# Pooling the attention values along an axis of one tensor, and the last 16 pooled keys of two pairs on VectorE

**Trace summary.** One profiled execution on the slowest core, in us unless ns is written; L12 is line 12 of the kernel. 1 busy time (PEld: TensorE's weight loads), 2 busy tenths in 40 slices (PEclk: granted clock), 3 DMA queues, 4 the chain that ended last, 5 costly groups with the idle time before them and its releaser, 6 DMA issues.

```text
span 857.7 us, 16743 instructions
## 1 busy us (share of the span) xinstructions
PE 840.1 (98%) x6136; PEld 713.9 (83%) x6136; DVE 551.2 (64%) x802; ACT 502.1 (59%) x895; POOL 202.5 (24%) x280
## 2 busy tenths in 40 slices
PE   8999899999999999999999999999999999999998
PEld 4777678788888888888888998999999998999997
DVE  6878977999999999999986553243233234234222
ACT  4778777889988898889885442232223223223222
POOL 8768874921010041520000002002002002001000
PEclk9999999999999999999999999999999999999999
DMA  9787666278477367431003002102202201200000
GB/s 282 209 263 222 204 241 239 82 262 301 159 265 287 142 217 224 136 89 38 26 29 72 12 1 81 31 1 75 35 0 69 39 3 41 61 7 21 17 1 37
DMA packets 69759, 96.98 MB, mean 113 GB/s; under 512 B 37587, under 2 KB 48817, under 8 KB 65593
## 3 DMA queue, kind: packets, MB, share of 16 engines
q1 hardware_dynamic: 59641, 48.22, 19.8%
q0 software_dynamic: 9872, 47.53, 15.7%
q10 hardware_dynamic: 176, 0.31, 0.1%
HBM read 73.30 MB, written 18.81 MB: 107 GB/s over the span
## 4 chain that ended last, share of the span: by engine, by line
PE 92%; POOL 3%; issue 2%; DVE 2%; ACT 1%; POOLq 0%; DVEq 0%; ACTq 0%
PE banks L1121 77%; PE banks L1183 2%; PE banks L1040 2%; PE banks L899 1%; PE banks L1019 1%; PE banks L1128 1%; PE banks L980 1%; PE banks L868 1%; PE banks L1009 1%; PE banks L907 1%; PE banks L1103 1%; DVE elo L1876 1%; PE banks L989 1%; POOL pin L621 1%; POOL xs L654 1%
## 5 line engine op out<-in xcount | busy, mean ns | idle before, releaser
L1876 DVE TENSOR_TENSOR elo<-wslot,ehi 128x1024 fp32r<-128x1024 f32 x196 | 237.1, 1225 | 18.9 <-ACT ehi L1430 12.3
L1430 ACT ACTIVATE ehi<-wslot 128x1024 fp32r (+1 forms) x196 | 205.9, 1059 | 18.7 <-PE banks L1121 17.7
L1977 DVE SCALAR_TENSOR_TENSOR fg<-fraw 128x384 f32<-128x384 f32 x96 | 53.6, 558 | 212.2 <-ACT fraw L1554 211.7
L1554 ACT ACTIVATE fraw<-banks 128x384 f32<-128x384 f32 x96 | 47.2, 492 | 227.5 <-PE banks L1121 227.5
L1121 PE MATMUL banks<-zhi,winhi 128*128 (+1 forms) x384 | 129.6, 338 | 0.2 <-DVE winlo L1894 0.2
L1121 PE MATMUL banks<-zhi,winlo 128*128 (+1 forms) x384 | 129.5, 337 | 0.0
L1121 PE MATMUL banks<-zlo,winhi 128*128 (+1 forms) x384 | 129.0, 336 | 0.0
L1121 PE MATMUL banks<-wouthi,flo 128*128 128x512 f32 x288 | 114.0, 396 | 0.0
L1121 PE MATMUL banks<-woutlo,fhi 128*128 128x512 f32 x288 | 113.7, 395 | 0.0
L1121 PE MATMUL banks<-wouthi,fhi 128*128 128x512 f32 x288 | 112.1, 389 | 0.5 <-issue 0.3
L849 POOL DMA_INDIRECT out_x<-o_sb,row_tok x15 | 14.6, 976 | 311.7 <-ACT o_sb L1545 308.6
(11 more groups left out here) (236 smaller groups left out, 1423.3 us busy)
## 6 DMA issues: line engine op xcount, KB each, us to landing
wslot<-in_w POOLq DMA_DIRECT2D x24, 1024.0 KB, 7.0
wslot<-in_w SPq DMA_DIRECT2D x8, 1024.0 KB, 7.7
xr<-xs SPq DMA_DIRECT2D x25, 272.0 KB, 2.7
ys<-y_sb SPq DMA_DIRECT2D x25, 256.0 KB, 4.0
qb<-in_qT SPq DMA_DIRECT2D x16, 288.0 KB, 4.3
kb<-in_kT SPq DMA_DIRECT2D x15, 288.0 KB, 5.5
vwin<-in_vtok SPq DMA_DIRECT2D x14, 280.0 KB
vq<-in_vtok SPq DMA_DIRECT2D x7, 512.0 KB, 4.1
```

Of the source, the lines that this page charges most:

```text
L1430: act.activation(ehi[:, ring_at(k), :], wslot[:, chunk_cols(offs[dt], matrix, half, c)], ACT.Copy).then_inc(s_ehi, 1)
L1554: act.activation(fraw[:, f % 2, :], banks[:, f % 2, 0:TB], ACT.Copy).then_inc(s_fhev, 1)
L1876: dve.tensor_tensor(elo[:, ring_at(k), :], wslot[:, chunk_cols(offs[dt], matrix, half, c)], ehi[:, ring_at(k), :].bitcast(F32), ALU.subtra ...
L1977: dve.scalar_tensor_tensor(out=fg[:, f % 2, :], in0=fraw[:, f % 2, :], scalar=0.01, in1=fraw[:, f % 2, :], op0=ALU.mult, op1=ALU.max).then ...
```

**Starting point.**

| what | before |
|---|---|
| time, median of 3 runs (lowest to highest) | 863.28 us (859.23 to 863.53) |
| the profiled execution: its time, its span | 859.38 us, 857.7 us |
| granted clock of TensorE, mean of the span | 0.996 |
| TensorE (PE) busy | 840.1 us, 98% |
| VectorE (DVE) busy | 551.2 us, 64% |
| ScalarE (ACT) busy | 502.1 us, 59% |
| GpSimd (POOL) busy | 202.5 us, 24% |
| 71.7 to 108.7 us: PE, DVE, ACT, POOL busy | 33.20, 32.53, 30.17, 30.57 us of 37.00 |
| 200 to 370 us: the same | 170.00, 159.14, 152.12, 35.64 us of 170.00 |
| the chain that ended last, by engine | PE 92%, POOL 3%, issue 2%, DVE 2%, ACT 1% |

**Reference program.**

```python
q_d = q.reshape(B, H, Sd, factor, D).mean(axis=3)      # B 4, H 8, Sd 144, factor 4, D 64
k_d = k.reshape(B, H, Sd, factor, D).mean(axis=3)
v_d = v.reshape(B, H, Sd, factor, D).mean(axis=3)
out_d = sm_attn(q_d, k_d, v_d)
out_up = np.repeat(out_d, factor, axis=2)
...
return (out_up + out_local).astype(np.float32)
```

**Change tried.** The values of 128 pooled keys keep their path, but VectorE sums the two halves with a reduction along an axis of one tensor. The 16 other pooled keys get a buffer of their own, `vtail`: the first pair of a load on partitions 0 to 15, the second on partitions 64 to 79. VectorE sums all four tokens of both pairs in one reduction (`add_last`). The second pair's probabilities are turned in a block of 80 columns, so that its last 16 keys come to partitions 64 to 79.

```diff
@@ -61,6 +61,7 @@
 assert all(QS[j] - WIN[j] == HALO for j in range(1, NJ - 1))
 KD = SD // 2
 KQ = (P, SD - P)
+TWO = QM + SD - P
 NQ = P
 NTOK = N // NQ
 LAG = 4
@@ -147,7 +148,8 @@
         woutlo = at("woutlo", [P, NF, DM], F32R, SLOTB)
 
         wslot = at("wslot", [P, SLOTS * 2 * WE], F32, LOW)
-        vq = at("vq", [P, 2, 2, FACTOR, 4 * D], F32, LOW + SLOTB + SLOTB // 2)
+        vq = at("vq", [P, 2, FACTOR, 4 * D], F32, LOW + SLOTB + SLOTB // 2)
+        vtail = at("vtail", [TWO, 2, FACTOR, 2 * D], F32, LOW + SLOTB + SLOTB // 2 + 8 * KB)
         winhi = at("winhi", [P, NF, KC * P], F32R, LOW)
         wouthi = at("wouthi", [P, NF, DM], F32R, LOW + SLOTB)
 
@@ -171,8 +173,9 @@
         pdT = put("pdT", [P, 2, 2, 2, SD])
         od_sb = put("od_sb", [P, 2, SD])
         qd = put("qd", [P, 3, SD])
-        vd = put("vd", [P, 3, 2, 2 * D])
-        vpool = put("vpool", [P, 2, 2, 2, 2 * D])
+        vd = put("vd", [P, 3, 2 * D])
+        vlast = put("vlast", [TWO, 2, 2 * D])
+        vpool = put("vpool", [P, 2, 2, 2 * D])
         put = packer(LOW + 3 * SLOTB, MISC)
         xr = put("xr", [P, 2, XW])
         xThi = put("xThi", [P, KC * P], F32R)
@@ -280,7 +283,9 @@
         s_vq = [sem(f"s_vq{i}") for i in range(2)]
         s_vq_first = sem("s_vq_first")
         s_vw_first = sem("s_vw_first")
+        s_vt = [sem(f"s_vt{i}") for i in range(2)]
         s_vp = sem("s_vp")
+        s_vlast = sem("s_vlast")
         s_dv = sem("s_dv")
         s_sda = sem("s_sda")
         s_score = sem("s_score")
@@ -457,10 +462,17 @@
 
             def load_vq(m, c0, c1, landed):
                 b, half = divmod(m, NP_ // 2)
-                for c in range(2):
-                    rows = vtok[b, c * P * FACTOR:(c * P + KQ[c]) * FACTOR, half * 4 * D + c0:half * 4 * D + c1]
-                    sp.dma_start(vq[0:KQ[c], m % 2, c, :, c0:c1], rows.rearrange("(p r) n -> p r n", r=FACTOR))\
-                        .then_inc(landed, 16)
+                rows = vtok[b, 0:P * FACTOR, half * 4 * D + c0:half * 4 * D + c1]
+                sp.dma_start(vq[:, m % 2, :, c0:c1], rows.rearrange("(p r) n -> p r n", r=FACTOR)).then_inc(landed, 16)
+
+            def load_tail(m):
+                b, half = divmod(m, NP_ // 2)
+                if m >= 2:
+                    sp.wait_ge(s_vlast, m - 1)
+                for i in range(2):
+                    rows = vtok[b, P * FACTOR:S, half * 4 * D + i * 2 * D:half * 4 * D + (i + 1) * 2 * D]
+                    sp.dma_start(vtail[i * QM:i * QM + KQ[1], m % 2], rows.rearrange("(p r) n -> p r n", r=FACTOR))\
+                        .then_inc(s_vt[m % 2], 16)
 
             def load_quarter(e, n):
                 c = n % 2 * WE // 2
@@ -474,6 +486,8 @@
             load_vq(0, 0, 2 * D, s_vq_first)
             load_qk(3)
             load_v(0, 0, 2 * D, s_vw_first)
+            sp.wait_ge(s_blank, 1)
+            load_tail(0)
             for s in range(NPAIR):
                 if s == 0:
                     load_vq(0, 2 * D, 4 * D, s_vq[0])
@@ -492,6 +506,7 @@
                 if s and s % 2 == 0:
                     if m >= 2:
                         sp.wait_ge(s_o6, 2 * m - 2)
+                    load_tail(m)
                     load_v(m, 0, 4 * D, s_vw[m % 2])
                 if s in QUARTER_AT:
                     load_quarter(*divmod(QUARTER_AT.index(s), 4))
@@ -622,19 +637,15 @@
 
             def pool_v(g):
 
-                if not g:
-                    gp.wait_ge(s_blank, 1)
                 m = g // 2
                 if g:
-                    gp.wait_ge(s_vq[m % 2], 32 * (m // 2 + 1))
+                    gp.wait_ge(s_vq[m % 2], 16 * (m // 2 + 1))
                 else:
-                    gp.wait_ge(s_vq_first, 32)
+                    gp.wait_ge(s_vq_first, 16)
                 if g >= 2:
                     gp.wait_ge(s_dv, g - 1)
-                v4 = vq[:, m % 2, :, :, g % 2 * 2 * D:(g % 2 + 1) * 2 * D]
-                gp.tensor_tensor(vpool[:, g % 2, 0], v4[:, 0, 0:2, :], v4[:, 0, 2:4, :], ALU.add)
-                few = slice(0, KQ[1])
-                gp.tensor_tensor(vpool[few, g % 2, 1], v4[few, 1, 0:2, :], v4[few, 1, 2:4, :], ALU.add).then_inc(s_vp, 1)
+                v4 = vq[:, m % 2, :, g % 2 * 2 * D:(g % 2 + 1) * 2 * D]
+                gp.tensor_tensor(vpool[:, g % 2], v4[:, 0:2, :], v4[:, 2:4, :], ALU.add).then_inc(s_vp, 1)
 
             def indices(b):
 
@@ -980,23 +991,29 @@
                         m = pe.transpose(banks[0:KHI, 3 + i, e * P:(e + 1) * P], two[:, 0:KHI], ident[:])
                     m.then_inc(s_t1, 1)
 
+            def key_rows(g, kc):
+
+                at = kc * (g % 2) * QM
+                return slice(at, at + KQ[kc])
+
             def turn_second(g):
 
                 pe.wait_ge(s_c1, 2 * g + 2)
                 pe.wait_ge(s_pdn, g + 1)
-                for kc in range(2):
+                turned = slice(0, P), slice(SD - (TWO if g % 2 else KQ[1]), SD)
+                for kc, keys in enumerate(turned):
                     for i in range(2):
-                        pe.transpose(banks[0:KQ[kc], 3, (2 * kc + i) * P:(2 * kc + i + 1) * P],
-                                     pdin[:, g % 3, i, kc * P:kc * P + KQ[kc]], ident[:])
-                for kc in range(2):
-                    m = pe.transpose(banks[0:KQ[kc], 4, kc * P:(kc + 1) * P],
-                                     pdin[:, g % 3, 2, kc * P:kc * P + KQ[kc]], ident[:])
+                        pe.transpose(banks[0:keys.stop - keys.start, 3, (2 * kc + i) * P:(2 * kc + i + 1) * P],
+                                     pdin[:, g % 3, i, keys], ident[:])
+                for kc, keys in enumerate(turned):
+                    m = pe.transpose(banks[0:keys.stop - keys.start, 4, kc * P:(kc + 1) * P], pdin[:, g % 3, 2, keys], ident[:])
                 m.then_inc(s_t2, 1)
 
             def outputs(g):
 
                 pe.wait_ge(s_c2, g + 1)
                 pe.wait_ge(s_dv, g + 1)
+                pe.wait_ge(s_vlast, g // 2 + 1)
                 if g:
                     pe.wait_ge(s_vw[g // 2 % 2], 64 * (g // 4 + 1))
                 else:
@@ -1005,9 +1022,9 @@
                     pe.wait_ge(s_xa, g)
                 for kc in range(2):
                     for i in range(2):
-                        h = slice(i * D, (i + 1) * D)
-                        pe.matmul(OA[h, OD_AT:OD_AT + SD], vd[0:KQ[kc], g % 3, kc, h], pdT[0:KQ[kc], g % 2, kc, i, :],
-                                  start=(kc == 0), stop=(kc == 1))
+                        h, rows = slice(i * D, (i + 1) * D), key_rows(g, kc)
+                        v = vlast[rows, g // 2 % 2, h] if kc else vd[rows, g % 3, h]
+                        pe.matmul(OA[h, OD_AT:OD_AT + SD], v, pdT[rows, g % 2, kc, i, :], start=(kc == 0), stop=(kc == 1))
                 for e in range(NE):
                     for r in range(2):
                         for a, bank in ((0, OA), (1, OB_)):
@@ -1599,7 +1616,7 @@
                 dve.wait_ge(s_dve, count(ins))
 
             dve.memset(zrow[:], 0.0).then_inc(s_ready, 1)
-            dve.memset(vpool[:, :, 1], 0.0).then_inc(s_blank, 1)
+            dve.memset(vtail[:], 0.0).then_inc(s_blank, 1)
             dve.memset(banks[:, 3:5, :], 0.0).then_inc(s_blank, 1)
 
 
@@ -1645,8 +1662,16 @@
                 dve.wait_ge(s_vp, g + 1)
                 if g >= 3:
                     dve.wait_ge(s_o6, g - 2)
-                dve.tensor_tensor(vd[:, g % 3], vpool[:, g % 2, :, 0], vpool[:, g % 2, :, 1], ALU.add)\
+                dve.tensor_reduce(vd[:, g % 3, :], vpool[:, g % 2].rearrange("p h n -> p n h"), AX, ALU.add)\
                     .then_inc(s_dv, 1)
+
+            def add_last(m):
+
+                dve.wait_ge(s_vt[m % 2], 32 * (m // 2 + 1))
+                if m >= 2:
+                    dve.wait_ge(s_o6, 2 * m - 2)
+                dve.tensor_reduce(vlast[:, m % 2, :], vtail[:, m % 2].rearrange("p r n -> p n r"), AX, ALU.add)\
+                    .then_inc(s_vlast, 1)
 
             def sums_down(g):
 
@@ -1790,6 +1815,10 @@
                     add_down(s - 3)
                 if 0 <= s - 2 < NPAIR - 2:
                     add_v(s - 2)
+                if s == 2:
+                    add_last(0)
+                if s >= 3 and s % 2 and s < NPAIR:
+                    add_last(s // 2)
 
             def rest_of_first(n):
                 matrix, _, half, c = FIRST[n]
```

**Predicted.** Attention was taken as bound by TensorE early (6.23 us a pair), then by GpSimd (6.88 us) from 71.76 to 108.76 us. Saving 3.3 us there gave 863.28 - 3.3, about 860.0 us, between 855.0 and 865.5.

**Effect.** The kernel now needs 1.0% less time.

| what | before | after |
|---|---|---|
| time, median (lowest to highest) | 861.25 us (858.08 to 863.53) | 851.46 us (850.80 to 852.69) |
| ratio, with its 95% interval | | 0.9897 (0.9867 to 0.9927) |
| the profiled execution: time, span | 859.38, 857.7 us | 852.69, 851.0 us |
| TensorE, VectorE, GpSimd busy | 840.1, 551.2, 202.5 us | 837.2, 551.2, 186.7 us |
| 71.7 to 108.7 us: PE, DVE, POOL busy | 33.20, 32.53, 30.57 us | 35.58, 32.77, 27.94 us |

The kernel became 1.0% faster, nearly three times what was forecast. The two spans differ by 857.7 - 851.0 = 6.7 us, and all of it is there when attention ends: the gathering products that follow start at 126.31 us before and at 119.39 us after, 6.9 us sooner.

The account below looks back on a forecast made before the run.

Parts of the forecast that it names:

- The tail's loads: Attention stage: loads of the last 16 pooled keys' values, issued a step or more ahead, should land in time; no size given.
- GpSimd's 0.69 us a pair: GpSimd's chain, 71.76 to 108.76 us: dropping its last-16-keys addition saves about 0.6 us in some five and a half pairs, 3.3 us.
- The reduction: VectorE, attention stage: summing the halves, 256 elements, should take about 0.42 us as a reduction instead of 1038 ns.
- The tail's reduction: VectorE, attention stage: the new sum over the last 16 pooled keys, 512 elements, should take about 0.68 us every second pair.
- The way to be slower: VectorE's tail reduction waits for load or output, delaying the next softmax: 8 x 0.68 = 5.4 us, about 869; slower: 0.13.
- The base: Whole kernel: the time before the change, taken as 863.28 us, from which the 3.3 us gain was subtracted.

**Why the prediction was wrong.**

The prediction was 860.0 us, between 855.0 and 865.5; the kernel took 851.46.

**Main cause.** The gain has two parts of like size. The new loads (one for the 128 keys' values instead of two, and the last 16 keys' values apart, a step later), alone in the kernel before, took it from 860.2 to 855.6 us (ratio 0.9948, interval 0.9930 to 0.9966). The two changes in the engines' work (GpSimd's addition over the 16 last keys gone, VectorE's add of two tensors made a reduction), together and with the old loads, took it from 860.6 to 857.1 us (0.9965, 0.9942 to 0.9989). With the loads and both changes, and the sum over the 16 last keys (the tail) left out, it took 851.7 us (0.9896), which is the whole measured gain. The two parts alone add up to 0.87% of 1.04%; what is missing lies within their intervals.

**The step that failed: the loads were taken as neutral.** "The tail's loads are issued a step or more ahead, so they should land in time" was all the prediction said of them. They carry the same bytes, and no wait for them was on the path; but they are worth 4.6 us. In the kernel before, traced twice, TensorE stops for 1.22 and 0.94 us at the same matmul some 52 us into the kernel, where it waits for no semaphore; in one of the two its granted clock fell behind that, to 0.73 of the full one over 4 us. With the loads changed alone, the mean granted clock rose from 0.9945 (13 runs of before) to 0.9974 (10 runs). In the runs of before, 0.001 of mean clock goes with 0.4 to 0.8 us, by a line through each of the four sets of runs, so the clock carries an estimated 1.0 to 2.3 us of the 4.6 (2.9 x 0.35 to 0.81). The rest is fewer or shorter pauses, or loads that come sooner; which was not separated. Between runs whose clock was 0.998 or more, the new loads still take off 4.3 us (859.3 to 855.0, medians of seven and six). Nor were the one load instead of two, the later tail and its own buffer told apart. What TensorE waits for in the pauses, a late packet of its own program, is shown in the last section. The prediction read the chain only from 71.76 to 108.76 us; 9.2 us for a pair that should take 6.2, at 50 us in the same trace, with a pause of TensorE that no wait explains, was there to be seen.

**GpSimd's 0.69 us a pair: the size was right, the reason half of it.** The prediction put 3.3 us on taking that instruction out, and in the two traces the stretch from the eighth to the fifteenth pair shrank from 48.25 to 45.16 us, by 3.1. But left out alone it gave no gain that is clear of the noise (858.7 us, 0.9963 to 1.0008). The floor under GpSimd's 6.88 us was not yet TensorE's 6.23 us but VectorE: with the instruction left out alone, undisturbed pairs took 6.48 to 6.70 us, and VectorE's add of two tensors took up to 2.94 us, because it was held until GpSimd's instructions were through.

**The reduction: right in its own length, mis-sized in its worth.** Predicted 0.42 us, measured 0.36 to 0.42 in the 16 pairs; the excess of the old add did come from GpSimd. The prediction counted it as 0.28 us a pair of VectorE's load, net of the tail, that frees nothing. Alone it indeed gave nothing (860.7 us, ratio 1.0004), as GpSimd's 6.88 us a pair stayed. But with the add put back into the changed kernel the time rose from 851.5 to 857.4 us. VectorE's blocked loop was nearly as long as GpSimd's, and each hid the other: of the pairs in that stretch four took 6.87 to 6.90 us each with the reduction alone, four 6.48 to 6.70 us with GpSimd's addition left out alone, and three TensorE's 6.23 to 6.24 us with both. That both are needed is shown by these pairs, and not by the times, whose intervals overlap for the addition left out alone (0.9963 to 1.0008) and for both (0.9942 to 0.9989). The Trainium skill, page "SBUF — State Buffer", section "Who interferes with whom", says that a VectorE instruction with two inputs in SBUF (the core's on-chip memory) contends with a GpSimd instruction that reads SBUF, and that a reduction on trn2 never contends. This case's traces agree: writing 256 elements a partition, the add took 0.36 to 2.94 us and the reduction 0.63 to 0.69; writing 128, the add took 0.23 to 2.43 us and the reduction 0.36 to 0.42. The same page of the Trainium skill, section "SBUF: two separate sides", has the loser blocked for the winner's whole instruction; the trace before shows more, an add of 2.89 us (from 92.07 us on) that waited for three in a row.

**The tail's reduction: mis-sized.** 0.68 us predicted, 1.06 to 1.09 measured, eight times. It cost nothing that can be seen in the time: the changed kernel (851.5 us, and 853.2 measured again, ratios 0.9897 and 0.9903) took what the one without it took (851.7, ratio 0.9896). Two of the eight stand in the chain of waits all the same, with 0.80 and 0.97 us.

**The way to be slower** that was feared, VectorE held up by the tail's load, did not occur: no wait stands before that reduction in the trace.

**The base.** The sum started from 863.28 us, the median of three runs; with a fourth run it was 861.25, and 859.9 to 860.6 us in the measurements that followed. That alone is 2 to 3 us of the miss in microseconds, none of it in the ratio.

**What to carry to other kernels.**

Where two engines' loops are about equally long, shortening one shows little or nothing: look at what the other does at that moment, and change both before judging either. An add of two SBUF tensors on VectorE beside a busy GpSimd is a candidate for a reduction over one tensor when its length in the trace varies from pair to pair: here that gave nothing alone, and was worth 6 us with the rest of the change. A load that is merged or moved is a change of its own: look for pauses of TensorE without a wait, and for a granted clock below 1, over the whole stage, not only where the chain looks bound.

**What the runs showed of the hardware that was not expected.**

TensorE's pauses without a wait come at fixed places of its program. With 15 of 48 matmuls left in one pair's outputs, some 52 us into the kernel, it stopped for 1.22 and 0.94 us in the kernel before, 0.94 us with the reduction alone, 0.67 us with GpSimd's addition left out, and 0.67 us with both and the old loads; in the two traces of the changed kernel no pause of over 0.25 us stands there.

The traces also tell what TensorE waits for at such places: its own program. They record the packets of the instruction queue (q8 on the page of the profile), 16 KB each and some 5.7 us apart. In the eleven traces, between 30 and 130 us, TensorE stops 33 times for 0.4 us or more with no wait named. Of these stops 31 end 1.2 to 1.7 us after such a packet has ended, where chance would put about one in twelve (before: packet from 50.73 to 52.08 us, matmuls again at 53.59). The two others end with a VectorE add of 2.89 us that was held by GpSimd. In the four traces that have the new loads and GpSimd's addition gone, the packet nearest to pair 5's first transpose starts 1.0 to 1.4 us ahead of it, and no pause stands there; in the seven others, the one of the new loads alone among them, it starts 0.1 to 0.7 us behind it. Why it comes sooner stays open, and no run moved a packet by itself.

The granted clock does not fall after every pause: it fell after one of 1.01 us, to 0.69 between 60 and 64 us, and stayed at 1.00 after one of 1.50 us. What tells them apart stays open.

A reduction's time is not set by the elements it reads alone: 512 elements on 128 partitions in groups of two took 0.69 us, 512 elements on 80 partitions in groups of four 1.07 us.
